# Joining visits of small products in a delta-rule and mixture-of-experts kernel

### What is the reference?

```python
k_n = k / (norm(k) + 1e-6)              # batch 4, 8 heads, 768 positions, head size 48
for t in range(S):                      # the delta rule, position by position
    y[t] = q[t] @ state
    state = state + beta[t] * outer(k_n[t], v[t] - state.T @ k_n[t])
h = x @ w_in                            # x is y as 3072 rows of 384; w_in 384 x 2048
x = (h * sigmoid(h)) @ w_out            # w_out 2048 x 384
skip = x @ w_skip                       # then a top-1 mixture of 8 experts, 384 -> 1024 -> 384
e = argmax(x @ w_gate); out = x + gate * (relu(x @ w1[e]) @ w2[e])   # where skip > 0
```

### What was edited?

Three things in the common order are changed. The diagonal products of two steps are issued in one slot (18 of odd pairs, 0 of even ones) where one step's stood there and the other's in the next slot; their eviction stays in slot 19 or 1. The first half of the key products of step 2p+3 moves from slot 27 to slot 24, behind the outputs, with its masks in slot 25; the second half moves from slot 30 to slot 28, where it stands directly ahead of the ranks of the expert choice, with its masks in slot 28. No product is added or taken away, and the waits in the helpers are as before.

```diff
-        GRAM_AT = {13: (2, 0), 19: (2, 1), 25: (3, 0)}, {6: (2, 0), 12: (2, 1), 27: (3, 0), 30: (3, 1)}
+        GRAM_AT = {13: (2, 0), 19: (2, 1), 25: (3, 0)}, {6: (2, 0), 12: (2, 1), 24: (3, 0), 28: (3, 1)}
+        MASK_BEHIND = {24: 25}
...
                         if 2 * p + n < T:
                             s["gram"](2 * p + n, a)
-                            if p:
+                            if p and at not in MASK_BEHIND:
+                                s["mask"](2 * p + n, a)
+                    if p:
+                        for x0, behind in MASK_BEHIND.items():
+                            n, a = GRAM_AT[1][x0]
+                            if at == behind and 2 * p + n < T:
                                 s["mask"](2 * p + n, a)
...
                     if p % 2 and x in (18, 19) and g + 2 < NQ:
-                        s["diag"](g + 2, x - 18)
-                        if x == 19:
-                            for e in range(2):
-                                s["evict"](g + 2, 0, e)
+                        for a in range(2):
+                            if x == 18:
+                                s["diag"](g + 2, a)
+                            else:
+                                s["evict"](g + 2, 0, a)
                     if p % 2 == 0 and p and x in (0, 1) and g + 1 < NQ:
-                        s["diag"](g + 1, 2 + x)
-                        if x == 1:
-                            for e in range(2):
-                                s["evict"](g + 1, 1, e)
+                        for a in range(2):
+                            if x == 0:
+                                s["diag"](g + 1, 2 + a)
+                            else:
+                                s["evict"](g + 1, 1, a)
```

### Where does the old version spend its time?

One profiled execution on the slowest core, in us unless ns is written; L12 is line 12 of the kernel. 1 busy time (PEld: TensorE's weight loads), 2 busy tenths in 40 slices (PEclk: granted clock), 3 DMA queues, 4 the chain that ended last, 5 costly groups with the idle time before them and its releaser, 6 DMA issues.

```text
span 808.0 us, 28760 instructions
## 1 busy us (share of the span) xinstructions
PE 777.4 (96%) x12073; PEld 711.0 (88%) x12073; DVE 567.0 (70%) x1503; ACT 360.1 (45%) x1024; POOL 114.2 (14%) x287
## 2 busy tenths in 40 slices
PE   5978999999999999999999999999999999999996
PEld 3547888999899999899999999999999989999996
DVE  7889888777577786778777687644424477777762
ACT  3734433534335343443434535253443545565551
POOL 1000000001020010101002010010102144444443
PEclk9989999999999999999999999999999999999999
DMA  8762021222301223112220111211005437666600
GB/s 278 241 231 73 24 74 48 88 68 68 100 23 68 70 66 100 42 67 74 68 94 23 67 48 52 83 42 48 22 29 190 132 118 221 222 216 207 208 30 32
DMA packets 48094, 79.83 MB, mean 99 GB/s; under 512 B 5840, under 2 KB 35498, under 8 KB 47968
## 3 DMA queue, kind: packets, MB, share of 16 engines
q1 hardware_dynamic: 44544, 73.07, 27.6%
q0 software_dynamic: 3424, 4.93, 2.0%
HBM read 67.05 MB, written 13.19 MB: 99 GB/s over the span
## 4 chain that ended last, share of the span: by engine, by line
PE 70%; issue 10%; DVE 7%; DMA 6%; POOL 5%; ACT 1%; POOLq 1%; SPq 0%; DVEq 0%; ACTq 0%
PE psum L1059 9%; PE psum L1035 9%; PE psum L1061 8%; PE psum L1060 8%; PE psum L1036 8%; PE psum L1037 8%; DMA out<-kv_t,ids_all 5%; PE psum L940 3%; PE psum L898 3%; DVE bp L1397 3%; PE psum L1008 2%; PE psum L954 2%; PE psum L918 2%; POOL idle L697 2%; PE psum L864 2%
## 5 line engine op out<-in xcount | busy, mean ns | idle before, releaser
L1035 PE MATMUL psum<-xt_hi,w_hi 128*128 128x256 f32 x768 | 225.0, 293 | 3.1 <-DVE xt_lo L1458 1.7
L1036 PE MATMUL psum<-xt_lo,w_hi 128*128 128x256 f32 x768 | 216.8, 282 | 0.0
L1037 PE MATMUL psum<-xt_hi,w_lo 128*128 128x256 f32 x768 | 216.6, 282 | 0.0
L1211 ACT ACTIVATE h_raw<-psum 128x256 f32<-128x256 f32 x192 | 73.7, 384 | 318.6 <-PE psum L1037 317.1
L1463 DVE TENSOR_TENSOR h_lo<-h_raw,h_hi 128x256 fp32r<-128x256 f32 x192 | 81.2, 423 | 154.9 <-ACT h_hi L1212 154.1
L1035 PEld LDWEIGHTS psum<-xt_hi,w_hi 128*128 128x128 f32 x768 | 144.5, 188 | 10.4 <-issue 2.2
L1037 PEld LDWEIGHTS psum<-xt_hi,w_lo 128*128 128x128 f32 x768 | 145.6, 190 | 0.0
L1036 PEld LDWEIGHTS psum<-xt_lo,w_hi 128*128 128x128 f32 x768 | 145.0, 189 | 0.0
L1059 PE MATMUL psum<-w_hi,h_hi 128*128 128x394 f32 x384 | 138.3, 360 | 0.8 <-DVE h_lo L1463 0.8
L1061 PE MATMUL psum<-w_hi,h_lo 128*128 128x394 f32 x384 | 131.1, 341 | 0.0
L1060 PE MATMUL psum<-w_lo,h_hi 128*128 128x394 f32 x384 | 131.0, 341 | 0.0
(11 more groups left out here) (188 smaller groups left out, 1097.3 us busy)
## 6 DMA issues: line engine op xcount, KB each, us to landing
kq_t<-kq SPq DMA_DIRECT2D x24, 512.0 KB, 3.3
bp<-moe_w SPq DMA_DIRECT2D x24, 512.0 KB, 4.8
kv_t<-kv SPq DMA_DIRECT2D x24, 384.0 KB, 3.1
bp<-moe_w SPq DMA_DIRECT2D x24, 384.0 KB, 4.1
kd<-kq SPq DMA_DIRECT2D x20, 256.0 KB, 3.4
x_table<-x_sb SPq DMA_DIRECT2D x13, 392.0 KB, 3.5
out<-x_sb SPq DMA_DIRECT2D x12, 384.0 KB, 3.7
dg<-moe_w SPq DMA_DIRECT2D x8, 384.0 KB, 3.8
```

The costliest lines, as they stand in the source:

```text
L1035: m(out, hi, x_hi, start=first, stop=False)
L1036: m(out, hi, x_lo, start=False, stop=False)
L1037: return m(out, lo, x_hi, start=False, stop=last)
L1211: a_.activation(h_raw[i % 2][:, :], up_ps[i % 2][:, 0:G2], ACT.Silu)
```

### How fast was the old version?

| | |
|---|---|
| time, three runs | 812.88 us median (810.77 to 813.17) |
| span of the profiled execution | 808.0 us |
| TensorE matmul busy | 777.4 us, 96% |
| VectorE busy | 567.0 us, 70% |
| ScalarE busy | 360.1 us, 45% |
| load of a step's keys and queries (`kq_t<-kq`), issue to landing | 3.3 us |

### What did the forecast say?

TensorE, 96% of the span at full clock, was taken to set the time. Removed seams of 1.4, 1.8 and 0.5 us sum to 3.7 us saved, giving 809.2 us, range 806.8 to 812.6.

### Faster or slower?

The edit cost 1.3% of the run time.

The change makes the kernel slower: 822.77 us median (821.03 to 824.87) against 813.02 us beside it, a ratio of 1.0134 with a 95% interval of 1.0113 to 1.0155. The profiled execution took 823.64 us, of which 822.0 are its span.

What follows compares the result with a forecast made beforehand.

Steps and rivals of the forecast that it cites:

- seams between small and full products: On TensorE, between small products and the 128x128 ones: 0.08 us more into a visit, 0.10 us more behind it.
- A lone visit of small products: On TensorE, one visit standing alone costs 0.18 us beyond its products; the seam between two small groups is free.
- the terms of 1.4 and 1.8 us: Diagonal products lose a lone visit in 8 places, 1.4 us; first-half key products move behind outputs in 10 pairs, 1.8 us.
- The third, 0.5 us for the second half ahead of the ranks: Second half of key products keeps its entry seam, at best loses its exit: 10 x (0 to 0.10), say 0.5 us.
- all of its 3.7 us: Sum of the three seam savings, claimed to lie wholly on TensorE's chain, with nothing later giving it back.
- the four mask products on VectorE: Listed under new waits: these products on VectorE were claimed to have more room than before; no size given.
- the unlikely other side: State sums or load about 0.6 us late in 10 pairs, instructions starved: about 815.2 us; chance of slower 0.07.
- The state sums: VectorE's sums, needed by the moved half, end at 264.78 us, outputs about 265.3: clear by 0.5 us.
- The key load: The key tile's load lands 3.3 us after issue, with about six slots; landing late was named as a danger.

### Why was the prediction wrong?

The forecast was 809.2 us with a range up to 812.6, and 822.77 us was measured, slower with certainty. It counted seams between small and full products on TensorE, which is busy 96% of the time, and held that nothing else moved.

**Main cause.** TensorE now waits twice for others, and each wait makes about half of the loss. One is for VectorE: with the masks of the second half of the key products in slot 28, ahead of h_lo (the low part of the first dense layer's result, which a `down` product needs), h_lo comes 0.9 us late in four odd pairs. Putting these masks back in slot 30 brought the changed kernel from 822.77 to 817.75 us. The other is for instructions: a joined visit of diagonal products runs through its short instructions faster than the next block of them arrives, and stops for up to 2.4 us. Joining done alone cost 0.63% (816.83 against 812.0 us). A smaller wait, of the ranks of the expert choice for xt_lo (the low part of a step's rows), takes back what the moved key products save.

**The seams were right, for two of three terms.** A lone visit of small products was priced at 0.18 us beyond its products. Measured in undisturbed pairs, the joined diagonal products saved 0.31 us in odd pairs and the first half of the key products about 0.2 us in each pair, so the terms of 1.4 and 1.8 us were there. The third, 0.5 us for the second half ahead of the ranks, was not: in pair 5 that move cost 0.28 us. Against savings of some 3 us stood losses of some 13, and 9.8 us remained.

**The steps that failed.** The forecast held that all of its 3.7 us lay on TensorE's chain and that nothing later gives them back. The first step of this that failed was the sentence that the four mask products on VectorE have more room than before. I had looked at the distance in slots from the products to their next user, and not at what stands behind the masks on VectorE: xt_lo behind those of slot 25, and behind those of slot 28 a 2.0 us transposition and then h_lo. A VectorE that is 70% busy still runs in a fixed order. In pair 3 of the changed kernel it came out of an idle time of 2.9 us and then had 7.6 us of unbroken work up to the h_lo of slot 31, where it had 6.0 before: one more set of masks, 1.65 us, now stands ahead of that h_lo and not behind it. TensorE waited 0.9 us for it. With key products alone moved, taking only this wait away brought 817.8 us to 814.41.

**The ranks.** The second half ahead of the ranks had been booked as a gain. In the changed kernel the ranks wait for xt_lo: 2.9 us in 8 pairs. With the first half moved alone and its masks ahead of xt_lo the ranks waited 7.9 us and the kernel took 822.33 us; with the masks behind xt_lo it took 813.43. So the second half in slot 28 hides part of a wait that the first half's masks make. The other order was no way out: with these masks behind xt_lo the second half waited 14.1 us for its PSUM banks, and the kernel took 823.98 us.

**The instructions.** This was the second step that failed. That longer runs of small products might starve TensorE of instructions stood in the forecast only as part of the unlikely other side. A record of such a product takes about 10 ns (128 in 1.3 us), and in pairs 1, 3 and 4 the joined visits stopped for 2.4, 2.4 and 1.0 us. The kernel before shows the sign of it, which I had passed over: 0.85 us at the same instruction of pair 1, 0.50 in pair 2 and 0.65 in pair 3, with no wait that the profile shows. Moving the whole program on by 32 products moved the stops to pairs 2, 7 and 8. And the trace shows the late supply: TensorE went on 1.3 to 1.6 us after a packet of 16,384 bytes had landed on its instruction queue, such as the one from 102.31 to 103.53 us ahead of the record at 105.02.

**The clock.** No term of the forecast had it. Behind the stop in pair 1 the granted clock was 0.50 of full speed from 105 to 110 us, the lower of its two levels of 1.2 and 2.4 GHz, which cost about 2.4 us: nine full products at 0.21 us instead of 0.12 (0.9), six at 0.33 instead of 0.18 (0.9), a visit of 0.80 instead of 0.48 (0.3) and the next few products (0.3). TensorE had been busy 1.66 of the 5 us before. With the visits of pair 1 alone kept apart the clock was 1.00 there, and the joined kernel fell from 1.0063 to 1.0019 of before.

**What was right beside the seams.** The state sums were called the tightest of the new waits: they made one wait, of 0.9 us. The key load, named as a danger, made none.

**What stays open.** A block boundary falls into the joined visits of pairs 2 and 5 to 8 too, without a stop in the changed kernel: there the packet had landed 2.7 us or more before TensorE reached the boundary. What decides when a packet is sent was not found. Before the stop of pair 1 it started 3.6 us after the record that stands 126 ahead of the stopped one, before those of pairs 3 and 4 0.9 and 0.6 us after it. Nor is it settled when a stop takes the clock down. It fell behind the stop of pair 1 in all four traces of kernels that join there (2.12 to 2.44 us), behind one of 1.90 us in pair 3 and behind one of 1.92 us in pair 2 of two others, but not behind stops of 1.71 to 2.37 us in pair 3 of the first four, nor behind 1.93 us in pair 7. The start of the program also varies: a stop near 10 us was 0.85 to 4.1 us long from trace to trace, and in seven traces, the changed kernel's among them, the clock fell at about 75 us too, ahead of every changed slot. So two spans can't be compared to the microsecond, and the gains and losses are read from slot to slot.

### What carries over to other kernels?

Before you move a piece of work, look at each engine's own order behind the new place: what follows the piece there, and when its input comes. A wait that vanishes on the busiest engine may be bought with one of the same engine further on.
Joining many short instructions into one run saves the seams (0.2 to 0.3 us each here) but can outrun the instruction supply; if the trace has any idle time put down to issue within such a run, a longer run can make it larger (0.85 to 2.44 us in pair 1 here; the 0.50 us of pair 2 went away in the changed kernel). Long instructions between short runs gave the supply time: 1.2 us here, for nine full products.

### What did the runs show of the hardware that was not expected?

- A joined run of 128 short records (about 10 ns each) can stop TensorE for 0.7 to 2.4 us. The places are fixed in the program, some multiple of about 126.3 matmul records apart: 116 records into the visit in pair 1, in the kernels with and without the other changes, and in other visits when 32 products stood ahead of everything.
- Every such stop ended 1.30 to 1.62 us after a packet of 16,384 bytes had landed on the instruction queue, in all fourteen traces.
- 64 records of fp32 products with 128x128 weights and 32 columns took 13.9 us at the start of the program, over 0.2 us each, against 10 ns for those with 64x32 weights later on.
- A stop of 2.44 us after a stretch with other idle time was followed by about 5 us at half the clock, and stops of 1.90 and 1.92 us in other pairs of other kernels by about 3 us of it. Stops of 0.83 to 1.12 us at the first place, and one of 2.37 us in pair 3, were not.
